# The first routed tile fetched early and outside the loops, and the split of one expert's second weights moved between engines

## What was changed

Expert 0 and expert 1 are taken out of the loops over experts, and the first tile of expert 0 runs without a test. SyncE (SP) fetches that tile as soon as the first eight token tiles are scattered and as many of the other four as are needed: only tile 8 if expert 0 has at least 128 tokens in the first nine tiles (an extra matmul counts them), else all. PE turns it once the last tile is ranked, and DVE computes the tables of tiles behind it. ACT waits for the tables and for all scatters only ahead of the fetch of the second tile. The second weights of expert 0 are split by ACT and DVE, one eighth behind each of two steps in chunks 2 and 3, and not by POOL. In the tail ACT copies the last turned tile ahead of the gates of the one before it, and DVE gives the slots of tile 9 ahead of the choice for tile 10. (Left out of the diff: the placing of four small new buffers and of three moved ones.)

```diff
--- before
+++ after
...
@@ -269,6 +271,8 @@
     slots_ready = sem("slots_ready")
     token_ids = sem("token_ids")
     sorted_out = sem("sorted_out")
+    sorted_late = sem("sorted_late")
+    need_ready = sem("need_ready")
     wr1_in = [sem(f"wr1_in{i}") for i in range(2)]
     wr2_in = [sem(f"wr2_in{i}") for i in range(2)]
     wr_hi = sem("wr_hi")
...
@@ -383,9 +387,15 @@
             return raw_w1[:, t, :], w1_hi[par][:, t, :], w1_lo[par][:, t, :]
         return raw1[:, t, :], w2_hi[par][:, t, :], w2_lo[par][:, t, :]
 
+    SECOND_AT = {c: {1: DT + 2 * (c - 2), 2: DT + 2 * (c - 2) + 1} for c in (2, 3)}
+    EARLY = 2 * TT // 3
+    LATE = TT - EARLY
+
     def for_routed(eng, expert):
 
-        with eng.Fori(0, (ER - 2) // 2) as it:
+        expert(0, 0, True)
+        expert(1, 1, True)
+        with eng.Fori(1, (ER - 2) // 2) as it:
             expert(it * 2, 0, True)
             expert(it * 2 + 1, 1, True)
         expert(ER - 2, 0, True)
...
@@ -395,8 +405,16 @@
 
 
 
-        a = eng.value_load(tile_at[0:1, bass.ds(e, 1)], min_val=0, max_val=MOST - 1)
-        b = eng.value_load(tile_at[0:1, bass.ds(e + 1, 1)], min_val=0, max_val=MOST)
+        if isinstance(e, int) and e == 0:
+            tile(0, parts)
+            eng.wait_ge(tables_ready, 1)
+            b = eng.value_load(tile_at[0:1, 1:2], min_val=1, max_val=MOST)
+            with eng.If(b > 1):
+                with eng.Fori(1, b) as s:
+                    tile(s, ())
+            return
+        a = eng.value_load(tile_at[0:1, bass.ds(e, 1)], min_val=1, max_val=MOST - 1)
+        b = eng.value_load(tile_at[0:1, bass.ds(e + 1, 1)], min_val=1, max_val=MOST)
         rest = a
         if parts:
             with eng.If(a < b):
...
@@ -482,8 +500,21 @@
 
         sp.wait_ge(w_split, 2 * E)
         load_routed(0, True)
-        sp.wait_ge(wr0_lo, PARTS)
-        load_routed(1, True)
+        for h in range(2):
+            sp.wait_ge(wr0_lo, 2 * h + 2)
+            t = slice(h * DT // 2, (h + 1) * DT // 2)
+            sp.dma_start(raw_w1[:, t, :], w1rv[1, :, t, :]).then_inc(wr1_in[h], 16)
+        for h in range(2):
+            sp.wait_ge(wr_lo, DT + 2 * h + 2)
+            t = slice(h * FT, (h + 1) * FT)
+            sp.dma_start(raw1[:, t, :], w2rv[1, :, t, :]).then_inc(wr2_in[h], 16)
+
+
+        sp.wait_ge(sorted_out, 16 * EARLY)
+        sp.wait_ge(need_ready, 1)
+        need = sp.value_load(need_i[0:1, 0:1], min_val=16, max_val=16 * LATE)
+        wait_apart(sp, sorted_late, need)
+        sp.dma_start(xs[:, :], sorted_tiles[0, :, :]).then_inc(xs_in, 16)
         with sp.Fori(2, ER) as e:
             load_routed(e)
...
@@ -599,7 +630,7 @@
         def split_first(i):
 
             src, hi, lo = weight_part(0, i)
-            pool.wait_ge((wr1_in if i < DT else wr2_in)[i % DT // 2], 16)
+            pool.wait_ge(wr1_in[i // 2], 16)
             g_.tensor_scalar(hi, src, 1.0, 1.0, ALU.mult, ALU.mult).then_inc(wr0_hi, 1)
             pool.wait_ge(wr0_hi, i + 1)
             g_.tensor_tensor(lo, src, hi.bitcast(F32), ALU.subtract).then_inc(wr0_lo, 1)
...
@@ -607,7 +638,7 @@
         def scatter(t):
             pool.wait_ge(slots_ready, t + 1)
             pool.indirect_dma_start(out=sorted_x[:, :], out_offset=bass.IndirectOffsetOnAxis(ap=slot[:, t:t + 1], axis=0),
-                                    in_=y1[:, t, :], in_offset=None).then_inc(sorted_out, 16)
+                                    in_=y1[:, t, :], in_offset=None).then_inc(sorted_out if t < EARLY else sorted_late, 16)
 
         pool.wait_ge(y_ready, TT * (2 * E - 1))
         for i in range(DT):
...
@@ -615,16 +646,10 @@
         pool.wait_ge(filled, 16 * (ER + 1))
         pool.wait_ge(out_written, 16)
         pool.wait_ge(token_ids, 1)
-        for t in range(CT):
+        for t in range(EARLY + 1):
             scatter(t)
-        pool.wait_ge(hidden, ((2 * E - 1) * CHUNKS + 2) * FT)
-        for i in range(2):
-            split_first(DT + i)
-        for t in range(CT, 2 * CT):
-            scatter(t)
-        for i in range(2, DT):
-            split_first(DT + i)
-        for t in range(2 * CT, TT):
+        pool.wait_ge(sorted_late, 16)
+        for t in range(EARLY + 1, TT):
             scatter(t)
 
         def tile(s, _):
...
@@ -640,7 +665,6 @@
         def expert(e, par, more):
             routed_tiles(pool, e, tile)
 
-        pool.wait_ge(tables_ready, 1)
         for_routed(pool, expert)
         end = pool.value_load(tile_at[0:1, ER:ER + 1], min_val=TT, max_val=MOST)
         wait_apart(pool, xs_in, end * 16 + 32)
...
@@ -709,10 +733,18 @@
             a_.activation(w_hi[0][:, :, :], raw0[:, :, :], ACT.Copy).then_inc(piece_hi, 1)
 
 
-        def hidden_hi(at):
+        def part_hi(e, par, i):
+
+            src, hi, _ = weight_part(par, i)
+            act.wait_ge((wr1_in if i < DT else wr2_in)[i % DT // 2], 16 * (e + 1))
+            a_.activation(hi, src, ACT.Copy).then_inc(wr_hi, 1)
+
+        def hidden_hi(at, between={}):
             for f in range(FT):
                 act.wait_ge(hidden, at * FT + f + 1)
                 a_.activation(ht_hi[:, f, :], ps[:, f % 2, 0:CH], ACT.Relu).then_inc(h_hi, 1)
+                if f in between:
+                    part_hi(0, 0, between[f])
 
         def copy_x2(t):
...
@@ -721,10 +753,12 @@
                 act.wait_ge(logits, t - 1)
             a_.activation(x2t[:, t % 2, :], ps[:, 5, :], ACT.Copy).then_inc(x2_copied, 1)
 
-        def gates(t):
+        def gates_copy(t):
 
             act.wait_ge(logits, t + 1)
             a_.activation(nlgt[:, t, :], ps[:, 7, t * 2 * ER:(t + 1) * 2 * ER], ACT.Copy, scale=-1.0).then_inc(lg_out, 1)
+
+        def gates(t):
             act.wait_ge(shifted, t + 1)
             if t >= 1:
                 act.wait_ge(gates_exp, 2 * t)
...
@@ -735,25 +769,23 @@
 
         with act.Fori(0, (2 * E - 1) * CHUNKS) as at:
             hidden_hi(at)
+        act.sem_inc(wr_hi, DT)
         for c in range(CHUNKS):
-            hidden_hi((2 * E - 1) * CHUNKS + c)
+            hidden_hi((2 * E - 1) * CHUNKS + c, SECOND_AT.get(c, {}))
             for k in range(c * CT, (c + 1) * CT):
                 if k >= 1:
                     copy_x2(k - 1)
+                    gates_copy(k - 1)
+                    if k == TT - 1:
+                        copy_x2(k)
                     gates(k - 1)
-        copy_x2(TT - 1)
+        gates_copy(TT - 1)
         gates(TT - 1)
 
 
-        def part_hi(e, par, i):
-
-            src, hi, _ = weight_part(par, i)
-            act.wait_ge((wr1_in if i < DT else wr2_in)[i % DT // 2], 16 * (e + 1))
-            a_.activation(hi, src, ACT.Copy).then_inc(wr_hi, 1)
-
         def load_rows(s):
 
-            if not isinstance(s, int):
+            if not isinstance(s, int) or s > 1:
                 wait_apart(act, xs_turned, s)
                 wait_apart(act, meta_kept, s)
             row = act.value_load(row_of[0:1, s:s + 1] if isinstance(s, int) else row_of[0:1, bass.ds(s, 1)],
...
@@ -794,17 +826,17 @@
             a_.activation(ys[:, :], ps[:, 4, :], ACT.Copy, scale=meta_now[:, 0:1]).then_inc(yr_scaled, 1)
 
         def expert(e, par, more):
-            if more:
-                a = act.value_load(tile_at[0:1, bass.ds(e, 1)], min_val=0, max_val=MOST)
+            if isinstance(e, int) and e == 0:
+                act.wait_ge(yr, 1)
+            elif more:
+                a = act.value_load(tile_at[0:1, bass.ds(e, 1)], min_val=1, max_val=MOST)
                 wait_apart(act, yr, a + 1)
             routed_tiles(act, e, tile, [lambda i=i: part_hi(e + 1, 1 - par, i) for i in range(PARTS)] if more else ())
 
-        act.sem_inc(wr_hi, PARTS)
-        act.wait_ge(tables_ready, 1)
-        act.wait_ge(sorted_out, 16 * TT)
-        load_rows(0)
         turn_tile(0)
         act.wait_ge(meta_kept, 1)
+        act.wait_ge(tables_ready, 1)
+        act.wait_ge(sorted_late, 16 * LATE)
         load_rows(1)
         for_routed(act, expert)
...
@@ -988,12 +1020,19 @@
         pn_flat = pn[:, :, :].rearrange("p e t -> p (e t)")
         dve.wait_ge(token_ids, 1)
 
-        def hidden_low(at):
+        def part_lo(e, par, i):
+            src, hi, lo = weight_part(par, i)
+            dve.wait_ge(wr_hi, PARTS * e + i + 1)
+            v_.tensor_tensor(lo, src, hi.bitcast(F32), ALU.subtract).then_inc(wr_lo, 1)
+
+        def hidden_low(at, between={}):
             for f in range(FT):
                 dve.wait_ge(h_hi, at * FT + f + 1)
                 v_.scalar_tensor_tensor(out=ht_lo[:, f, :], in0=ps[:, f % 2, 0:CH], scalar=0.0,
                                         in1=ht_hi[:, f, :].bitcast(F32), op0=ALU.max,
                                         op1=ALU.subtract).then_inc(h_lo, 1)
+                if f in between:
+                    part_lo(0, 0, between[f])
 
         def add_rows(at, c, e, t):
             dve.wait_ge(y_ready, at * CT + t + 1)
...
@@ -1031,6 +1070,8 @@
         def give_slots(k):
 
             dve.wait_ge(ranked, k + 1)
```

(80 more changed lines are left out.)

## What the kernel has to compute

```python
def _moe2_ref(x, w_gate, w_output_gate, w1, w2):        # x [1536, 512], w1 [8, 512, 1024], w2 [8, 1024, 512]
    logits = x @ w_gate
    e_idx = np.argmax(logits, axis=1)
    logits_s = logits - logits.max(-1, keepdims=True)
    probs = np.exp(logits_s)
    probs /= probs.sum(-1, keepdims=True) + 1e-09
    gate_w = probs[np.arange(N), e_idx]
    eom = 1.0 / (1.0 + np.exp(-(x @ w_output_gate)))
    out = np.zeros((N, D), dtype=np.float32)
    for e in range(E):
        mask = e_idx == e
        if not mask.any():
            continue
        h = np.maximum(x[mask] @ w1[e], 0.0)
        ye = h @ w2[e]
        out[mask] = gate_w[mask, None] * eom[mask, e, None] * ye
    return out

# before it: x = _moe_ref(_attn_ref(q, k, v), ...), where for each of 4 dense experts
#   out += p[:, e:e + 1] * (np.maximum(x @ w1[e], 0.0) @ w2[e])
```

## The kernel as it stood

| what | value |
| --- | --- |
| time, median of 3 runs | 921.22 us (920.15 to 922.74) |
| the profiled execution's own time | 919.16 us |
| its span | 917.5 us |
| PE busy, share of the span | 856.0 us, 93% |
| DVE busy | 360.8 us, 39% |
| ACT busy | 270.6 us, 29% |
| POOL busy | 223.3 us, 24% |
| chain that ended last | PE 82%, DVE 6%, ACT 4%, issue 3%, ACTq 2% |
| mean granted TensorE clock | 0.978 of full speed |

### Its profile

One profiled execution on the slowest core, in us unless ns is written; L12 is line 12 of the kernel. 1 busy time (PEld: TensorE's weight loads), 2 busy tenths in 40 slices (PEclk: granted clock), 3 DMA queues, 4 the chain that ended last, 5 costly groups with the idle time before them and its releaser, 6 DMA issues.

```text
span 917.5 us, 13953 instructions
## 1 busy us (share of the span) xinstructions
PE 856.0 (93%) x4577; PEld 723.0 (79%) x4578; DVE 360.8 (39%) x920; ACT 270.6 (29%) x604; POOL 223.3 (24%) x216
## 2 busy tenths in 40 slices
PE   4999869999999999999999999999884999999996
PEld 2555549899899998998989989989773778777775
DVE  6566642222222222222222222225554524444861
ACT  3677751111011011110111101112211544545752
POOL 4455586014023032041050050061341001011010
PEclk9999979999999999999999999999996999999999
DMA  9444419924106006006000004000051616355831
GB/s 226 102 103 97 99 53 367 370 77 165 65 0 211 19 0 230 0 0 230 0 0 0 0 22 161 0 1 36 24 207 70 215 48 219 107 184 184 296 123 45
DMA packets 89941, 99.86 MB, mean 109 GB/s; under 512 B 53102, under 2 KB 53102, under 8 KB 89904
## 3 DMA queue, kind: packets, MB, share of 16 engines
q1 hardware_dynamic: 85216, 88.35, 29.9%
q0 software_dynamic: 2240, 6.58, 1.8%
q10 hardware_dynamic: 2448, 4.49, 1.6%
HBM read 66.94 MB, written 33.26 MB: 109 GB/s over the span
## 4 chain that ended last, share of the span: by engine, by line
PE 82%; DVE 6%; ACT 4%; issue 3%; ACTq 2%; POOL 1%; DMA 1%; SPq 0%; DVEq 0%; POOLq 0%
PE ps L1249 29%; PE ps L1261 29%; PE ps L1362 9%; PE ps L1350 5%; PE ps L1152 3%; ACT w_hi L752 2%; PE ps L1136 2%; PE ps L1176 1%; PE ps L1162 1%; PE ps L1297 1%; PE ps L1339 1%; DVE sc L914 1%; PE ps L1333 1%; POOL w_lo L550 1%; DVE q_t L865 1%
## 5 line engine op out<-in xcount | busy, mean ns | idle before, releaser
L1249 PE MATMUL ps<-xt,w_hi 128*128 (+1 forms) x1024 | 264.5, 339 | 9.9 <-DVE ht_lo L994 6.0
L1249 PEld LDWEIGHTS ps<-xt,w_hi 128*128 128x128 f32 x1024 | 188.4, 191 | 13.1 <-DVE ht_lo L994 6.6
L715 ACT ACTIVATE ht_hi<-ps 128x384 fp32r<-128x384 f32 x128 | 62.7, 492 | 440.3 <-PE ps L1249 440.3
L1249 PE MATMUL ps<-xt,w_lo 128*128 (+1 forms) x512 | 173.2, 338 | 0.0
L1261 PE MATMUL ps<-w_hi,ht_hi 128*128 128x512 f32 x384 | 151.1, 393 | 0.0
L1261 PE MATMUL ps<-w_hi,ht_lo 128*128 128x512 f32 x384 | 150.2, 391 | 0.0
L1261 PE MATMUL ps<-w_lo,ht_hi 128*128 128x512 f32 x384 | 150.0, 391 | 0.0
L994 DVE SCALAR_TENSOR_TENSOR ht_lo<-ps,ht_hi 128x384 fp32r<-128x384 f32 x128 | 71.1, 557 | 193.9 <-ACT ht_hi L715 193.9
L1006 DVE SCALAR_TENSOR_TENSOR y<-ps,pn,y 128x512 f32 (+1 forms) x96 | 72.1, 751 | 183.1 <-PE ps L1261 183.1
L586 POOL TENSOR_SCALAR w_hi<-raw 128x4096 fp32r<-128x4096 f32 x7 | 25.4, 3633 | 319.2 <-PE ps L1261 314.9
L1249 PEld LDWEIGHTS ps<-xt,w_lo 128*128 128x128 f32 x512 | 97.6, 191 | 0.0
(11 more groups left out here) (150 smaller groups left out, 1012.2 us busy)
## 6 DMA issues: line engine op xcount, KB each, us to landing
raw<-in_moe_w_dram SPq DMA_DIRECT2D x48, 1024.0 KB, 7.0
sorted_x<-fill SPq DMA_DIRECT2D x8, 3096.0 KB, 17.0
xs<-sorted_x ACTq DMA_DIRECT2D x17, 258.0 KB, 2.7
qk<-in_k_dram SPq DMA_DIRECT2D x16, 192.0 KB, 3.0
qk<-in_q_dram SPq DMA_DIRECT2D x16, 192.0 KB, 3.3
v_own<-in_v_dram SPq DMA_DIRECT2D x16, 192.0 KB, 2.6
v_near<-in_v_dram SPq DMA_DIRECT2D x16, 120.0 KB, 2.5
v_near<-in_v_dram SPq DMA_DIRECT2D x16, 40.0 KB, 2.5
```

What stands on the lines that cost most here:

```text
L715: a_.activation(ht_hi[:, f, :], ps[:, f % 2, 0:CH], ACT.Relu).then_inc(h_hi, 1)
L1249: last = t_.matmul(ps[:, f % 2, 0:CH], w[hf][:, d, fc], x_flat[:, x], start=(d == 0 and z == 0), stop=(d == DT - 1 and z == 2))
```

## Forecast, written ahead of the run

PE was taken to bound the stretch, save when DVE is late and while it stands for the first sorted tile. Gains of 7.5 + 7.5 + 1.1 less 1 for code made 15.1 us, so 906.0 us, range 901 to 913.

## Measured

Change in run time: -1.5%.

The change takes 906.78 us (five executions, 905.70 to 911.13) where the kernel before takes 921.22 us. The ratio is 0.9853 (0.9832 to 0.9875), 14.4 us less.

What follows compares the result with a forecast made beforehand.

Steps and rivals of the forecast that it cites:

- POOL's splits slow DVE, and DVE holds up PE: Chunks 2 and 3: two PE waits for DVE's low part, 6.0 us together, plus restarts; 9.3 us should go.
- net 7.5 us predicted: Dense chunks 2 and 3: 9.3 us gained without POOL's splits, minus 1.8 us for their replacements.
- the 1.8 us that the new splits on ACT and DVE were to cost: Chunks 2 and 3: the split behind step 2 delays step 3's low part by 0.9 us in each.
- The lower clock behind a wait: Chunks 2 and 3: after each wait 24 matmuls take 5.75 and 6.01 us, not 4.21; 3.3 us more in all.
- The early fetch: Passage to routed tiles: PE's 8.7 us stand for the first sorted tile shrinks, net about 7.5 us.
- The rest of the passage: Passage to routed tiles: besides the fetch's 7.5 us, about 1.1 of the 1.8 us wait for the turned tile goes.
- copying the last turned tile first: Tail before the routed tiles: takes about 1.1 us of PE's 1.8 us wait.
- foreseen, with 0.5 us: First routed tile: ACT, waiting for the tables while PE multiplies, is about 0.5 us later at the first hidden copy.
- 1 us for new code: Experts taken out of the loops: the unrolled experts may cost 1 us in new code.
- Nothing ahead of the touched stretch moves: Ahead of the last dense chunks: no term counted; only everything behind was said to move with PE.

Runs made afterwards that it cites:

- second profile of the old order of work: The kernel before with 320 bytes of padding ahead of the attention buffers, nothing else changed: 924.21 us beside 921.61, ratio 1.0026.

## Review

### Why the prediction was right in its time, and where its sum was not

The prediction was 906.0 us and the time is 906.78, but two of its errors cancel, and that it came so close is luck. The main cause of the gain is what it named: TensorE (PE) no longer stands twice for 3.0 us in the last dense chunks, and it waits 0.5 us for the first routed tile instead of 8.7. The change gained 17.9 us in the stretch that it touches and lost 3.0 us in the attention stage, which the prediction did not look at. In that stretch the "chunks" are PE's four last dense chunks, and the "passage" is what lies between them and the first routed matmul.

- **POOL's splits slow DVE, and DVE holds up PE.** Right. With the second weights split by POOL again and all else as changed, the kernel took 915.44 us instead of 906.31, and both 3.0 us waits of PE for the low part of the hidden units were back. Beside POOL's 2.40 us pass a DVE operation on eight columns took 2.21 us instead of 0.23. The Trainium skill, "GPSIMD Engine Reference", Specifications, says of GpSimd's SBUF interfaces that they are "Shared with VectorE (contention with DVE instructions in a 2-port perf mode or with two SBUF inputs)". The trace agrees for two of the three small DVE operations that were held to the end of a POOL pass, which have two inputs in SBUF; five others beside one such pass, with one such input, took their usual 0.14 to 0.17 us. The third, the one of 2.21 us, has one input and a scalar for each partition in SBUF, and no run here shows whether it falls under the quote's other case.
- **The size of that term: net 7.5 us predicted, 9.4 measured between the profiles** (8.1 between the changed kernel and the one with POOL's splits back, and 8.1 against a second profile of the old order of work). The step that failed is the 1.8 us that the new splits on ACT and DVE were to cost, 0.9 us in each of two chunks, for the low part of hidden step 3, the fourth and last, coming late. It did not come late: the low parts follow each other by 2.08 us where no split lies between them and by 2.09 and 2.08 where one does. Each split fits into its step of 2.1 us, and ends on DVE about when the next high part is ready. The code has slack behind it too: the semaphore of the low parts starts at 2, so the mix waits for each part in its own turn, and its tenth matmul, the first that waits for the fourth part, starts 1.2 us after that part is done (655.83 and 654.59 us). PE has no wait for DVE's low parts in either chunk after the change, and each takes its 48 hidden matmuls in one piece of 8.42 us.
- **The lower clock behind a wait.** 3.3 us had been counted for the two restarts. It varies between executions: in the profile before, the 24 matmuls behind the waits took 5.75 and 6.01 us, with the old order of work and moved buffers 6.00 and 4.43, with POOL's splits back 6.00 and 4.46; at full clock they take 4.21. The same two restarts cost 3.3 us in the first and 2.0 in the other two, which is why the two waits were worth 9.4 us in one pair of profiles and 8.1 in the others.
- **The early fetch.** Right, and the largest part of the passage. With the fetch held back until all twelve token tiles were scattered the kernel took 912.51 us, and PE stood 7.6 us for the tile instead of 0.5; the passage was 7.1 us longer. 7.5 us had been counted for the fetch (its stated terms, 8.7 less 1 and 0.5, make 7.2). The count of tokens routed to expert 0 did let the fetch go once nine tiles were scattered: the fetch was issued at 695.42 us, ahead of the last three scatters at 695.46, 698.67 and 699.94. The tile was not quite in place when PE asked for it: 0.3 to 0.6 us of wait were left.
- **The rest of the passage.** 7.5 us for the fetch and 1.1 for copying the last turned tile first, 8.6 together, were predicted. The passage itself fell by 9.3 us, and 0.9 came back in the first routed tile, so 8.4 in all. The way in which it came back was foreseen, with 0.5 us: ScalarE now waits for the tables, which DVE computes behind the first tile, so its first weight part starts 4.1 us after the first routed matmul (705.14 after 701.04) instead of 3.3 (713.16 after 709.87). Against the second profile of the old order of work, whose first routed matmuls ran longer at the lower clock, the passage fell by 9.4 us and only 0.3 came back.
- **1 us for new code.** Missed. From the first matmul with second weights to the end the kernel takes 199.50 and 199.44 us after and 199.63 before; taking two experts out of the loops cost nothing there.
- **Nothing ahead of the touched stretch moves.** The prediction let everything behind the stretch move with PE and put what lies ahead of it at nothing, without a reason. This step failed outright, by 3.0 us. Five small buffers of the change lie ahead of the attention buffers and move them by 320 bytes. That padding alone took the kernel before from 921.61 to 924.21 us, and 192 bytes more, which bring the buffers back to a multiple of 256, took the change from 906.31 to 903.29. The loads of k landed in a median of 3.5 to 3.7 us at the moved address and 3.0 to 3.1 at the aligned one. The Trainium skill, "DMA: Bandwidth & Descriptors", How a descriptor splits into AXI transactions, has a rule for reads, that a transaction "must start from a 256B-aligned address", so that for a descriptor that starts elsewhere bytes ahead of its start are fetched unused. Here the destination of pieces of 256 bytes (64 floats) is what moved, and the runs show a cost on that side; whether it is the same mechanism was not tried.

The sum with measured terms: 9.4 us in the chunks, 9.3 in the passage, 0.9 given back and 0.1 in the rest make 17.9; less 3.0 for the addresses it is 14.9, against 14.4 (921.22 to 906.78) and 15.3 (921.61 to 906.31) measured. With the buffers of both kernels at the moved addresses the order of work alone gains 17.9 us (924.21 to 906.31), with both aligned 18.3 (921.61 to 903.29). The predicted 15.1 had 2.8 us too little gain and 3.0 us too little loss.

### What to carry to other kernels

Read the placement lines of a diff as well as its instructions: a few bytes ahead of a buffer that is loaded in 256-byte pieces move every later buffer, and here that took back 3 us of 18. Keep such buffers at multiples of 256 bytes, or place new small ones behind (two offsets were tried, 0 and 64 bytes past a multiple of 256). Where a long chain of tiny DVE operations lies on the path, look at what POOL does at the same time, and at which of them have two inputs in SBUF. And when a wait is costed, look at how much of the step is idle and at the semaphore's starting value before saying what an added operation delays.

### What the runs showed of the hardware that was not expected

- SBUF destinations at 64 modulo 256 bytes slowed 192 KB loads made of 256-byte pieces from 3.0 or 3.1 to between 3.5 and 3.7 us (q: 3.3 or 3.4 to 4.0 or 4.1), and the kernels lost 2.6 and 3.0 us by it.
- Small DVE operations beside a GpSimd pass of 2.34 us over 1024 columns part in two kinds: one with two inputs in SBUF took 1.60 us instead of 0.16 and ended with the pass; five with one such input took their usual 0.14 to 0.17 us.
- TensorE takes a different time from one execution to another to come back to the full clock (2.4 GHz): the first routed matmuls ran at the lower level for 3.0 us in the profile before, for 5.7 and 4.0 us in two profiles of the change, and for 5.2 us in the change aligned. With the first tile 8.96, 8.90 and 9.00 us long in those last three, the clock did not set its length; PE waited for ScalarE there. In the old order of work it did: 8.00 us with 3.0 at the lower level, 8.58 with 5.2.
- One execution of five of the change was 4.3 us above the median. Against the profile of an execution 6.0 us faster, the whole difference lies ahead of the last chunks (610.60 against 604.58 us), and the granted clock of its first 100 us was 0.88 against 1.00.
